# Interleaving the weight product with the expert layers in batches of four parts instead of eight

**Profiler page.** The page is one execution under the profiler, slowest core; times in us unless marked ns, Lnnn a source line. Parts: engine busy times, 40 slices in busy tenths (PEclk is TensorE's granted clock), DMA queues, the critical chain, the costliest instruction groups (busy, mean ns, idle before and its releaser), DMA issues.

```text
span 390.3 us, 10222 instructions
## 1 busy us (share of the span) xinstructions
PE 369.6 (95%) x4215; PEld 276.1 (71%) x4215; DVE 159.4 (41%) x274; ACT 128.2 (33%) x248; POOL 165.2 (42%) x161
## 2 busy tenths in 40 slices
PE   2999999998999999999999999699899999999996
PEld 2887686876777687555656554478788888888885
DVE  1554475455545464350031002778733332233320
ACT  1022313221323144322252222421733454534442
POOL 1563232223222330753555550776745554545530
PEclk9999999999999999999999999989999999999999
DMA  7996999899899978779899970265406655556322
GB/s 247 395 365 230 398 392 391 310 395 389 312 371 336 393 279 338 280 256 417 348 419 422 419 303 2 41 166 155 131 23 223 225 200 186 189 170 234 117 107 107
DMA packets 37884, 104.25 MB, mean 267 GB/s; under 512 B 3988, under 2 KB 6484, under 8 KB 34004
## 3 DMA queue, kind: packets, MB, share of 16 engines
q1 hardware_dynamic: 37844, 103.66, 71.6%
HBM read 93.32 MB, written 10.32 MB: 266 GB/s over the span
## 4 chain that ended last, share of the span: by engine, by line
PE 90%; DVE 3%; issue 2%; DMA 1%; ACT 1%; POOL 1%; SPq 1%; DVEq 0%; ACTq 0%
PE psum L1018 27%; PE psum L827 12%; PE psum L718 10%; PE psum L684 8%; PE psum L842 7%; PE psum L747 5%; PE psum L983 5%; PE psum L704 4%; PE psum L733 4%; PE psum L782 3%; PE psum L758 2%; DMA pkg_sb<-in_tiles 1%; DVE pair_lo L1393 1%; DVE pair_sum L1379 1%; PE psum L952 1%
## 5 line engine op out<-in xcount | busy, mean ns | idle before, releaser
L650 POOL TENSOR_TENSOR feat<-c_sb 128x512 f32<-128x512 f32 x45 | 56.5, 1266 | 47.5 <-PE psum L1018 46.0
L1219 DVE TENSOR_TENSOR weights_t<-psum,const_sb 128x512 f32<-128x512 f32 x72 | 46.3, 684 | 32.0 <-PE psum L684 32.0
L591 POOL TENSOR_TENSOR pkg_sb<-pkg_sb,const_sb 128x512 f32<-128x512 f32 x27 | 28.2, 1043 | 70.1 <-DMA pkg_sb<-in_tiles 70.1
L1018 PE MATMUL psum<-m_hi,feat_hi 128*128 128x512 f32 x144 | 56.0, 389 | 0.0
L1018 PE MATMUL psum<-m_lo,feat_hi 128*128 128x512 f32 x144 | 56.0, 389 | 0.0
L1018 PE MATMUL psum<-m_hi,feat_lo 128*128 128x512 f32 x144 | 56.0, 389 | 0.0
L428 DVE TENSOR_TENSOR feat_lo<-feat,feat_hi 128x512 fp32r<-128x512 f32 x32 | 24.0, 749 | 63.3 <-ACT feat_hi L1163 62.2
L1163 ACT CAST feat_hi<-feat 128x512 fp32r<-128x512 f32 x45 | 27.6, 622 | 38.6 <-POOL feat L650 38.6
L624 POOL TENSOR_TENSOR w_lo<-fold_raw,w_hi 128x512 fp32r<-128x512 f32 x16 | 20.7, 1296 | 44.4 <-ACT wo_hi L1095 44.4
L1037 ACT COPY state_sb<-psum 128x256 f32<-128x256 f32 x32 | 11.9, 373 | 74.2 <-PE psum L733 74.2
L684 PE MATMUL psum<-pkg_sb 64*64 64x128 f32 (+1 forms) x864 | 28.1, 267 | 7.3 <-DMA pkg_sb<-in_tiles 6.9
(11 more groups left out here) (138 smaller groups left out, 572.9 us busy)
## 6 DMA issues: line engine op xcount, KB each, us to landing
pkg_sb<-in_tiles SPq DMA_DIRECT2D x59, 256.0 KB, 6.3
pkg_sb<-in_tiles SPq DMA_DIRECT2D x23, 512.0 KB, 7.1
c_sb<-c_rows SPq DMA_DIRECT2D x45, 256.0 KB
unit_a<-in_units SPq DMA_DIRECT2D x11, 1024.0 KB, 11.0
unit_x<-in_units SPq DMA_DIRECT2D x9, 1024.0 KB, 7.8
out<-out_sb SPq DMA_DIRECT2D x36, 256.0 KB, 2.1
fold_raw<-in_fold SPq DMA_DIRECT2D x12, 512.0 KB, 6.8
unit_a<-in_units SPq DMA_DIRECT2D x12, 512.0 KB, 7.8
```

Of the source, the lines that this page charges most:

```text
L591: nc.gpsimd.tensor_tensor(v_nat(g, t).rearrange("p (h d) -> p h d", h=HEADS), v_nat(g, t).rearrange("p (h d) -> p h d", h=HEADS), decay.un ...
L650: nc.gpsimd.tensor_tensor(feat[:, k, :], c_sb[:, s, x, :], c_sb[:, s, y, :], ALU.mult).then_inc(feat_ready, 1)
L1018: last = mm(psum[:, OUT + b, :], x, y, start=(at == 0 and m == 0), stop=(at == 4 and m == 2))
L1219: tt(weights_t[:, (2 * t + odd) % 4, :].rearrange("p (k b n) -> p k b n", k=2, b=2), psum[:, odd, :].rearrange("p (k b n) -> p k b n", k=2 ...
```

**Old kernel.**

- time, median of 3: 392.05 us
- the profiled execution's own time: 392.05 us
- its span: 390.3 us
- TensorE matmul (PE) busy: 369.6 us (95%)
- GpSimd (POOL) busy: 165.2 us (42%)
- VectorE (DVE) busy: 159.4 us (41%)
- ScalarE (ACT) busy: 128.2 us (33%)
- share of the ending chain, L827 (parts): 12%
- share of the ending chain, L842 (units): 7%
- mean granted TensorE clock: 0.996

**Computes.**

```python
logits = x @ phi                      # 32 slots: 8 experts, 4 slots each
slot_input = (softmax over tokens of logits).T @ x
for e in range(8):
    slot_out[e] = np.maximum(slot_input[e] @ w1[e], 0.0) @ w2[e]   # 512->1024->512
x = (softmax over slots of logits) @ slot_out
# second stage
a, b = x @ fw1, x @ fw2               # 512 -> 1024
out = ((a * b) @ w3) @ w_out          # 1024 -> 1024 -> 512
```

**Modification.** The eight-part batches after every fourth unit become four-part batches after every second unit. The total of parts and units, and every wait, are the same. By the end of unit 3, 20 parts are done where it was 16; the parts run out after unit 25 where it was after unit 27. On ScalarE the two relu steps stand two `split_hi` steps later.

Number of parts after a unit (a batch marked T is followed by the turning of the hidden layer):

| | |
|---|---|
| before | u3: 4, u7: 8 T, u11: 8, u15: 8 T, u19: 8, u23: 8, u27: 5 |
| after | u1, u3, u5: 4 each, u7: 4 T, u9, u11, u13: 4 each, u15: 4 T, u17, u19, u21, u23: 4 each, u25: 1 |

```diff
-        W_HIGH_BEFORE, RELU_BEFORE = 9, (6, 10)
+        W_HIGH_BEFORE, RELU_BEFORE = 9, (8, 12)
...
             for u in range(32):
                 if u in (8, 16):
 
-                    fold(8)
+                    fold(4)
                     turn_hidden(u // 8 - 1)
                 if u in (16, 24):
                     pe.wait_ge(hid_t_ready, 2 if u == 16 else 4)
                 expert_unit(u)
-                if u % 4 == 3 and u not in (7, 15, 31):
-                    fold(4 if u == 3 else 8)
+                if u % 2 == 1 and u not in (7, 15, 31):
+                    fold(4)
                 if u == 25:
                     turn_slots(0)
```

**After the run.** The kernel now needs 0.79% more time.

The changed kernel takes 396.78 us, the median of 20 runs, beside 393.39 us for 20 runs of the kernel before. The ratio is 1.0079 with a 95% interval of 1.0052 to 1.0104: slower, by about 3.1 us (2.0 to 4.1). An execution can be clearly slower than the others, as the longest of the changed one is (403.88 us); the ratio leaves such out and so is a little under that of the two medians. The kernel before is itself 1.3 us above the 392.05 us that its first three runs gave.

The account below looks back on a forecast made before the run. The prediction took TensorE's own work to bound the stage, with no gap to close. Added boundaries, 6 x 0.23 + 5 x 0.13 = about 2.0 us, slightly reduced, gave 392.05 + 1.9 = 393.9 us, range 392.5 to 395.3.

Parts of the forecast that it names:

- the stage is TensorE-bound and has no gap to close: Between 172 and 241 us: TensorE's own work bounds the kernel, and the chain shows no idle gap a gain could close.
- The price of boundaries: In the unit loop: 6 more batch starts at 0.23 us and 5 more unit stretches at 0.13, about 2.0 us.
- No new wait: At the ninth and tenth steps operands stay ahead: tenth ready 5.7 us after the eighth's end, wanted after 6.65.
- The feared way to a slower kernel, waits at the small batches,: Late casts or subtractions use up 0.9 us spare at the tenth step; TensorE waits 2 us more: 396 us.
- the last sum: Whole kernel: 392.05 + 1.9 = 393.9 us, range 392.5 to 395.3.
- The starting point: Whole kernel before the change, taken as 392.05 us.
- The added time: In the unit loop: 1.9 us, from about 2.0 less a little where a batch ends in transposes.
- the chance of 0.51: Whole kernel: chance given to the same time, by the 0.5% bound, beside faster 0.04 and slower 0.45.

**Why the prediction was wrong in size and right in kind.**

The stretch of the kernel in question ("the stage") runs from the first unit (four matmuls on 1 MB of the experts' weights) to the last four units. In it TensorE alternates stretches of units with batches of parts (three matmuls each of the weight product W). The main cause of the slowdown is that TensorE changes between two shapes of weights more often. A part uses weights of 128 x 128, the full width of the array; a unit uses weights of 128 x 32, four of them side by side on strips of the array. Each time TensorE goes from one to the other it loses between one and two tenths of a microsecond. The change made 13 batches out of 7 and 14 stretches of units out of 9, and the stage grew from 68.94 to 71.21 us. With parts made in plain float32 at full width, a pair of units took 1.85 us and a batch 3.63; with the same parts cut into strips of 32 columns, they took 1.72 and 3.43, in the same order and with the same waits. A stretch of units between full-width work so costs 0.13 us and a batch of parts between units 0.20, together 0.33. The Trainium skill says in TensorEngine Tiling (Array Packing), section Key Properties, that "Changing tiling mode (not just tile) drains the TensorE". The runs agree in so far as time is lost at each change of width and gone without one; the draining itself is in no row, and the price is that of the runs.

**That the stage is TensorE-bound and has no gap to close** was right. The chain of the changed kernel runs on without a break, and every four-part batch found its operands ready.

**The price of boundaries** was the right term, sized too small. The prediction took 0.23 us for a batch and 0.13 for a stretch of units from the differences 5.67 - 2.95 and 3.57 - 1.85, and summed 2.0 us, then 1.9 after a deduction for batches that end in transposes. The stage grew by 2.27. Added up over the loop, units cost 0.65 us more, just as forecast (28.69 to 29.34). Parts cost 1.84 us more (34.90 to 36.74) where 1.4 was forecast: eleven of the twelve full batches took 2.97 to 3.00 us, and not the 2.95 of the one four-part batch that the old trace had. Transposes gave 0.21 us back (2.58 to 2.37).

What was missed shows in the starts of the single matmuls. Batch of eight parts of the kernel before, its first, second, thirteenth and last matmul:
```profile
182.13 0.50 PE L827 MATMUL psum<-wo_hi,w_hi 128*128 128x512 f32 x1
182.47 0.40 PE L827 MATMUL psum<-wo_lo,w_hi 128*128 128x512 f32 x1
...
184.98 0.39 PE L827 MATMUL psum<-wo_hi,w_hi 128*128 128x512 f32 x1
...
187.47 0.40 PE L827 MATMUL psum<-wo_hi,w_lo 128*128 128x512 f32 x1
```
Batch of four parts of the changed kernel, its first, second and twelfth matmul and the units behind it:
```profile
180.63 0.50 PE L827 MATMUL psum<-wo_hi,w_hi 128*128 128x512 f32 x1
180.97 0.40 PE L827 MATMUL psum<-wo_lo,w_hi 128*128 128x512 f32 x1
...
183.30 0.39 PE L827 MATMUL psum<-wo_hi,w_lo 128*128 128x512 f32 x1
183.61 1.92 PE L842 MATMUL psum<-unit_a,slot_in 128*32 128x512 f32 x16
```
At the change of width the first two starts lie 0.34 us apart, and the units begin 0.31 after the last matmul, where matmuls inside a batch are about 0.23 apart. That is 0.11 + 0.08 = 0.19 us, nearly the 0.20 of the float32 kernels. Inside the batch the matmuls of the changed kernel start 0.233 us apart (2.33 for ten) from first to last, while those of the old long batch come closer together, from 0.228 (2.51 for eleven) to 0.226 (2.49 for eleven). An estimate from these figures: of the stage's 2.27 us, 5 x 0.33 = about 1.6 us are changes of width, and the other 0.6 us are matmuls that follow each other more slowly in small batches. The prediction compared a short batch with a long one, whose second half runs at the closer spacing, and took its 2.95 us for every short batch. Why the spacing differs wasn't tried.

The price holds over a wide span, if not to the hundredth: with one batch and one stretch fewer than before the stage took 68.58 us, with the change in the first half alone 70.67, with two parts after every unit (25 batches, 27 stretches) 76.24, of which 0.48 are a wait.

**No new wait** was right, with little to spare. The narrowest place was forecast at the tenth of the sixteen steps of four parts, whose last operand GpSimd makes: ready 5.7 us after the eighth step's end, wanted after 6.65. It was ready after 5.76 and wanted after 6.70. With two parts after every unit, which makes the ninth step start 1 us after the eighth, a wait of 0.48 us did appear. No wait for a load of the units stands in the chain of the stage.

**The feared way to a slower kernel, waits at the small batches,** did not come. The prediction gave no term to the two relu steps on ScalarE that were moved along with the batches, but it is they that keep the waits away: with the relus left in their old place TensorE stood 4.9 us twice, and the kernel took 407.28 us.

**What failed was the last sum**, 392.05 + 1.9 = 393.9 us with a range up to 395.3, where 396.78 was measured. The steps that failed are its two terms, both too small. The starting point, 392.05 us, was the median of three runs; twenty gave 393.39, with single runs from 391.23 to 397.38, so 1.3 us of the miss are there. The added time, 1.9 us, came out as 2.27 in the stage, 0.4 more, for the four-part batches took 2.97 to 3.00 us and not 2.95. Even from the better starting point the sum would have given 395.3 us. The last 1.1 us are in no place that the traces show: the two medians differ by 3.4 us, the stage by 2.27. The change of 2.27 us, 1.0058 of 393.39, lies inside the measured interval of 1.0052 to 1.0104, so the runs do not call for a second cause, nor do they rule one out. Against a second cost that grows with the number of batches speaks the kernel with two parts after every unit, where the whole kernel took 7.4 us more than before (5.0 to 9.7) and the stage alone 7.30. Ahead of the stage, in code that the change does not touch, unit 0 started at 172.1 us in the profile before and at 174.0 after, but also at 172.5, 173.4, 174.7 and 175.4 in the four kernels of the experiments that are the same up to there; behind it the two profiles agree to 0.1 us. Whether the whole of the remaining 1.1 us is such scatter is not settled. The range was too narrow for a starting point known from three runs, and the chance of 0.51 for "within 0.5%" was too high for a sum that already came to 0.5%.

**What to carry to other kernels.**

Where TensorE is the bound and works on two kinds of matmul with different tile widths, group them: each further round of parts and units cost 0.35 to 0.45 us here (2.27 us for five more stretches, 4.55 for the next thirteen, the wait left out). Finer interleaving then has to close a wait that the chain shows, of more than that. Read the price from the trace by comparing a group of n with a group of 2n, and look at the starts of the single matmuls too: 5.67 - 2.95 gave 0.23 us a batch, the new batches against the old long one 2 x 2.99 - 5.67 = 0.31. A stage that is full is not yet a stage at its best, since such losses count as busy. And give a range the spread of the starting time as well as that of the change.

**What the runs showed of the hardware that was not expected.**

- Plain float32 parts at full width and on four 32-column strips took the same time inside a batch, 0.86 us a part (3.43 / 4), although the strips need four times the matmuls (32 for a batch where full width has 8), so the four strips of a part must run side by side.
- After TensorE stood for 4.9 us, in the kernel with the relus in their old place, the next batch ran at a granted clock of 0.50, the 1.2 GHz level, and took 5.46 us in place of 3.00. A wait of 4.9 us so cost 7.4.
- A wait that is already met cost TensorE nothing that can be seen: with two parts after every unit, batches that begin within a step and wait for nothing took 1.59 to 1.60 us (one 1.62), as did those that begin a step with waits for its operands.
